# Keys by block transposes and scores on two row groups in a fused recurrence and feed-forward kernel

## The diff under test

From unit 20 on the keys no longer pass through TensorE. SyncE stores a chunk's scaled keys to memory (`k_rows`), loads them back with their 32x32 blocks moved, and VectorE turns the blocks with two transposes of 128x256 a chunk into `key_halves`, one head of each pair on partitions 0 to 47 and the other on 64 to 111. ScalarE copies only the receptances. The score matmuls take 48 rows each, on the two halves of the partitions, and the second head's scores go to the last quarter of `ps_x` in place of the unit's own bank; the mask is applied by two instructions. The block buffer of the inputs is shared with the keys, so the orders of SyncE's and GpSimd's queues are changed.

```diff
@@ -113,6 +114,7 @@
...
         kT = dec[:, 4 * H * HP:].rearrange("p (a e t) -> p a e t", a=RING, e=2)
+        key_halves = dec[:, 4 * H * HP:].rearrange("p (s a t) -> p s a t", s=RING, a=2)
         r_fac = sb("r_fac", [P, DM])
...
@@ -279,6 +285,17 @@
...
 
+        def keys_turned_at(at):
+
+            a = begins.get(at - 8)
+            if at == 2:
+                return CHUNKS_AHEAD
+            return a // PAIRS + 1 if a is not None and a % PAIRS == 0 and a // PAIRS < NC - 1 else None
+
+        def half_of(a):
+
+            return (a - LEAD) // 2
+
         def chunk_after(a):
...
@@ -291,10 +308,23 @@
...
         def blocks_turned_at(at):
-            return ended_before(at, 5)
+
+            if scores_at(at + 1) is not None:
+                return None
+            if ended_before(at, 5) is not None:
+                return ended_before(at, 5)
+            return ended_before(at, 6) if scores_at(at) is not None else None
 
         def input_at(at):
-            return ended_before(at, 6)
+            return blocks_turned_at(at - 1)
+
+        def inputs_before(at):
+
+            return TURNED_PE + sum(input_at(b) is not None for b in range(at))
+
+        def scores_place(a, e):
+
+            return ps_x[:, 3 * P:4 * P] if a >= LEAD and e else unit_bank(a)[:, (2 + e) * P:(3 + e) * P]
 
...
@@ -456,12 +486,28 @@
...
                 sp.wait_ge(y_sent, 16 * (c - TURNED_PE + 1))
-                if c > TURNED_PE:
+                sp.wait_ge(keys_turned, 2 * (min(c + 1, NC - 1) - CHUNKS_AHEAD + 1))
+                if c == NC - 1:
                     sp.wait_ge(xs_turned, c)
...
                                  src).then_inc(y_blocks_in, 16)
+
+            def send_keys(c):
+                sp.wait_ge(dec_done, c + 1)
+                if c >= CHUNKS_AHEAD + 2:
+                    sp.wait_ge(keys_turned, 2 * (c - CHUNKS_AHEAD - 1))
+                sp.dma_start(k_rows[c % 2], k_dec[:, c % 2, :, :].rearrange("p h d -> p (h d)")).then_inc(keys_sent, 16)
+
+            def load_keys(c):
+                sp.wait_ge(keys_sent, 16 * (c - CHUNKS_AHEAD + 1))
+                if c > CHUNKS_AHEAD:
+                    sp.wait_ge(xs_turned, c - 1)
+                for b in range(4):
+                    src = k_rows[c % 2].rearrange("(q t) (a b i) -> b t a q i", q=4, a=PAIRS, b=4)[b]
+                    sp.dma_start(blocks[32 * b:32 * (b + 1), :].rearrange("t (a q i) -> t a q i", a=PAIRS, q=4),
+                                 src).then_inc(key_blocks_in, 16)
 
...
@@ -538,33 +586,45 @@
...
             load_weights(6)
+            send_keys(6)
+            load_keys(6)
             load_weights(7)
...
             load_weights(9)
+            send_keys(7)
+            load_keys(7)
             load_weights(10)
...
             load_part(0)
-            send_rows(7)
-            load_blocks(7)
+            send_keys(8)
+            load_keys(8)
             for c in range(FIRST_PREP, NC):
...
                     load_chunk(c + 2)
+                send_rows(c - 1)
+                if c + 1 < NC:
+                    send_keys(c + 1)
+                load_blocks(c - 1)
+                if i:
+                    store_part(i - 1)
                 if (i + 2) % 4 == 0 and i + 2 < NPREP:
                     load_part((i + 2) // 4)
-                store_part(i)
+                if c + 1 < NC:
+                    load_keys(c + 1)
                 if c * P == FIRST[j + 1]:
                     store_y1(j - 1)
-                send_rows(c)
-                load_blocks(c)
-                store_part(i + 1)
+                store_part(i)
+            send_rows(NC - 1)
+            load_blocks(NC - 1)
+            store_part(NPREP - 1)
             load_rows(0)
...
@@ -657,6 +717,8 @@
...
                     pool.wait_ge(unit_done, PAIRS * (c - 1))
+                if c >= CHUNKS_AHEAD + 2:
+                    pool.wait_ge(keys_sent, 16 * (c - CHUNKS_AHEAD - 1))
                 if c >= CHUNKS_AHEAD:
...
@@ -828,32 +890,30 @@
...
             norm_factor(6)
+            pool.wait_ge(hlo_done, 7)
             start_bonus(7)
...
             norm_factor(7)
-            pool.wait_ge(xs_done, 8)
-            start_bonus(8)
-            weigh_bonus(8)
-            part_sums(0)
-            part_sums(1)
             for c in range(FIRST_PREP, NC):
                 i = 2 * (c - FIRST_PREP)
-                if c > FIRST_PREP:
-                    start_bonus(c)
-                    weigh_bonus(c)
+                if c < NC - 1:
+                    scale(c + 1)
+                start_bonus(c)
+                weigh_bonus(c)
+                if i:
+                    part_lo(i - 1)
+                else:
+                    part_sums(0)
+                part_sums(i + 1)
                 finish_bonus(c)
                 part_lo(i)
-                if c < NC - 1:
-                    scale(c + 1)
                 if i + 2 < NPREP:
...
                 norm_factor(c)
-                part_lo(i + 1)
-                if i + 3 < NPREP:
-                    part_sums(i + 3)
+            part_lo(NPREP - 1)
             for f in range(4):
...
@@ -926,7 +986,7 @@
...
                 src = unit_bank(a)
-                for e in range(2):
+                for e in range(2 if a < LEAD else 0):
                     rows = slice(e * HP, e * HP + D)
...
@@ -1214,6 +1274,10 @@
...
                     dve.wait_ge(unit_done, a - 1)
+                if a >= LEAD:
+                    dve.tensor_tensor(scoreT[:, a % 2, 0, :], scores_place(a, 0), mask, ALU.mult)
+                    dve.tensor_tensor(scoreT[:, a % 2, 1, :], scores_place(a, 1), mask, ALU.mult).then_inc(masked, 1)
+                    return
                 dve.tensor_tensor(scoreT[:, a % 2, :, :], unit_bank(a)[:, 2 * P:4 * P].rearrange("p (e t) -> p e t", e=2),
...
@@ -1256,6 +1320,14 @@
...
 
+            def turn_keys(c):
+                dve.wait_ge(key_blocks_in, 64 * (c - CHUNKS_AHEAD + 1))
+                for half in range(2):
+                    n = 2 * (c - CHUNKS_AHEAD) + half
+                    dve.wait_ge(scores_done, max(LEAD, LEAD + 2 * n - 4))
+                    dve.transpose(key_halves[:, n % RING, :, :].rearrange("p a t -> p (a t)"),
+                                  blocks[:, 2 * P * half:2 * P * (half + 1)]).then_inc(keys_turned, 1)
+
             def turn_blocks(c):
...
@@ -1301,8 +1373,10 @@
...
                     add_bonus(chunk_ended_at(at))
-                if ended_before(at, 1) is not None:
+                if ended_before(at, 1) is not None and at > 1:
                     normalise(ended_before(at, 1))
+                if keys_turned_at(at) is not None:
+                    turn_keys(keys_turned_at(at))
                 if blocks_turned_at(at) is not None:
...
@@ -1453,6 +1527,8 @@
...
                 silu(n)
+                if n == 0:
+                    normalise(CHUNKS_AHEAD - 1)
                 beside(3 * n + 2)
...
@@ -1544,13 +1620,20 @@
...
                     pe.wait_ge(masked, a - 2 if a < LEAD else a)
-                pe.transpose(unit_bank(a)[0:HW, 0:P], both(k_dec, c % 2, pair), ident)
+                if a < LEAD:
+                    pe.transpose(unit_bank(a)[0:HW, 0:P], both(k_dec, c % 2, pair), ident)
                 pe.transpose(unit_bank(a)[0:HW, P:2 * P], both(r_dec, c % 2, pair), ident).then_inc(turned, 1)
 
-            def scores(a):
+            def scores(a, at=0):
                 pe.wait_ge(turned_read, a + 1)
+                if a >= LEAD:
+                    pe.wait_ge(keys_turned, half_of(a) + 1)
+                    pe.wait_ge(xlo_done, inputs_before(at))
                 for e in range(2):
-                    last = pe.matmul(unit_bank(a)[:, (2 + e) * P:(3 + e) * P], kT[:, a % RING, e, :], rT[:, a % RING, :],
+                    rows = slice(e * HP, e * HP + D)
+                    keys, others = (kT[:, a % RING, e, :], rT[:, a % RING, :]) if a < LEAD else \
+                        (key_halves[rows, half_of(a) % RING, a % 2, :], rT[rows, a % RING, :])
+                    last = pe.matmul(scores_place(a, e), keys, others,
                                      start=True, stop=True, skip_group_check=True)
...
@@ -1729,7 +1812,7 @@
...
                 if scores_at(at) is not None:
-                    scores(scores_at(at))
+                    scores(scores_at(at), at)
 
...
```

More of the change, by code:

```diff
@@ L95, in fused_attention_ffn @@
         w_parts = nc.dram_tensor("w_parts", (2 * TRIPLES, P, RANK * 2 * P), f32, kind="Internal").ap()
+        k_rows = nc.dram_tensor("k_rows", (2, P, H * HP), f32, kind="Internal").ap()
         y_rows = nc.dram_tensor("y_rows", (2, P, DM), f32, kind="Internal").ap()
@@ L134, in fused_attention_ffn @@
         flag = sb("flag", [1, 1], mybir.dt.int32)
-        y_blocks = sb("y_blocks", [P, DM])
+        blocks = sb("blocks", [P, H * HP])
+        y_blocks = blocks[:, 0:DM]
         cst = sb("cst", [P, 2 * P])
@@ L241, in fused_attention_ffn @@
         y_blocks_in = sem("y_blocks_in")
```

(5 more changed lines are left out.)

## The program it belongs to

```python
for t in range(S):
    kt, vt, rt = (k[:, :, t], v[:, :, t], r[:, :, t])
    cur = np.einsum('bhd,bhe->bhde', u[None] * kt, vt)
    y[:, :, t] = np.einsum('bhd,bhde->bhe', rt, state + cur)
    state = w[None, :, :, None] * state + np.einsum('bhd,bhe->bhde', kt, vt)
# layer 1, x = y as (3072, 384)
xn = x / np.sqrt(np.mean(x * x, axis=-1, keepdims=True) + 1e-06) * rms_g
g = xn @ w_gate
x = (g / (1 + np.exp(-g))) * (xn @ w_val) @ w_out
# layer 2
gate = 1.0 / (1.0 + np.exp(-(x @ w_gate2)))
out = gate * (x @ w_val2) @ w_out2
```

## The kernel as it stood

| | before |
|---|---|
| median of 3 runs | 1010.83 us |
| profiled execution, its own time | 1010.66 us |
| its span in the trace | 1009.1 us |
| TensorE busy | 997.3 us (99%) |
| VectorE, ScalarE, GpSimd busy | 605.0, 485.7, 479.2 us |
| chain that ended last, by engine | PE 85%, issue 6%, POOL 6% |
| granted TensorE clock | 0.999 |

### One profiled run, no edit

One profiled execution on the slowest core, in us unless ns is written; L12 is line 12 of the kernel. 1 busy time (PEld: TensorE's weight loads), 2 busy tenths in 40 slices (PEclk: granted clock), 3 DMA queues, 4 the chain that ended last, 5 costly groups with the idle time before them and its releaser, 6 DMA issues.

```text
span 1009.1 us, 16966 instructions
## 1 busy us (share of the span) xinstructions
PE 997.3 (99%) x5568; PEld 909.4 (90%) x5568; DVE 605.0 (60%) x1181; ACT 485.7 (48%) x1188; POOL 479.2 (47%) x595
## 2 busy tenths in 40 slices
PE   9999999999999999999999999999999999999998
PEld 8888888888888888888888889999999999999997
DVE  7856655445445444544444546668666866686664
ACT  6644443434433434344333436557555755575552
POOL 6734355573566366546615703526352644262222
PEclk9999999999999999999999999999999999999999
DMA  8544334252435153323143568755755575556531
GB/s 195 117 102 110 94 84 113 76 135 78 111 85 136 61 133 96 103 80 109 58 130 133 185 229 259 260 160 155 250 159 160 154 254 162 159 151 212 158 94 50
DMA packets 164366, 140.11 MB, mean 139 GB/s; under 512 B 112433, under 2 KB 133810, under 8 KB 163762
## 3 DMA queue, kind: packets, MB, share of 16 engines
q1 hardware_dynamic: 163026, 138.77, 47.2%
q10 hardware_dynamic: 1248, 0.20, 0.1%
HBM read 105.12 MB, written 33.82 MB: 138 GB/s over the span
## 4 chain that ended last, share of the span: by engine, by line
PE 85%; issue 6%; POOL 6%; DVE 1%; ACT 1%; POOLq 0%; DVEq 0%; ACTq 0%
PE acc L1633 12%; PE ps_v L1597 12%; PE ps_g L1597 11%; PE acc L1705 5%; PE acc L1704 5%; PE acc L1703 5%; PE ps_t L1553 3%; PE ps_y L1575 3%; PE ps_x L1681 2%; PE ps_x L1683 2%; PE ps_x L1682 2%; PE ps_y L1683 2%; PE ps_y L1682 2%; PE ps_y L1681 2%; POOL xh L732 1%
## 5 line engine op out<-in xcount | busy, mean ns | idle before, releaser
L780 POOL TENSOR_TENSOR xh<-stage,xh 128x384 fp32r<-128x384 f32 x96 | 98.7, 1047 | 190.6 <-ACT xh L1037 189.4
L1633 PE MATMUL acc<-xh,arena 128*128 128x512 f32 x648 | 165.1, 398 | 0.8 <-DVE xh L1289 0.8
L1597 PE MATMUL ps_v<-xh,arena 128*128 128x512 f32 x648 | 164.5, 398 | 0.0
L1597 PE MATMUL ps_g<-xh,arena 128*128 128x512 f32 x648 | 164.5, 398 | 0.0
L1633 PEld LDWEIGHTS acc<-xh,arena 128*128 128x128 f32 x648 | 117.8, 188 | 23.1 <-DVE xh L1289 1.1
L1597 PEld LDWEIGHTS ps_v<-xh,arena 128*128 128x128 f32 x648 | 117.8, 188 | 22.4
L1597 PEld LDWEIGHTS ps_g<-xh,arena 128*128 128x128 f32 x648 | 117.7, 188 | 22.3
L931 ACT COPY dec<-ps_t 48x128 f32<-48x128 f32 x166 | 43.2, 260 | 167.0 <-PE ps_t L1548 166.0
L973 ACT CAST xh<-hid 128x512 fp32r<-128x512 f32 x72 | 44.6, 620 | 112.3 <-DVE hid L1284 112.1
L732 POOL TENSOR_TENSOR xh<-stage,xh 128x512 fp32r<-128x512 f32 (+1 forms) x32 | 41.3, 1291 | 119.0 <-ACT xh L1001 119.0
L1704 PE MATMUL acc<-arena,xh 128*128 128x384 f32 x276 | 92.2, 334 | 0.0
(11 more groups left out here) (257 smaller groups left out, 2377.4 us busy)
## 6 DMA issues: line engine op xcount, KB each, us to landing
arena<-w_parts SPq DMA_DIRECT2D x160, 384.0 KB, 3.4
w_parts<-xh SPq DMA_DIRECT2D x24, 512.0 KB, 2.7
raw<-in_r SPq DMA_DIRECT2D x24, 192.0 KB, 3.6
raw<-in_v SPq DMA_DIRECT2D x24, 192.0 KB, 4.0
y<-y_stage SPq DMA_DIRECT2D x6, 768.0 KB, 4.1
dec<-y SPq DMA_DIRECT2D x4, 1152.0 KB, 8.5
w_down<-xh SPq DMA_DIRECT2D x12, 384.0 KB, 2.6
arena<-w_down SPq DMA_DIRECT2D x4, 1152.0 KB, 6.3
```

What stands on the lines that cost most here:

```text
L780: pool.tensor_tensor(h_part(p, u, 1), sig[:, u, :], h_part(p, u, 0).bitcast(f32), ALU.subtract).then_inc(hlo2_done, 1)
L1597: last = pe.matmul(out_ap, lhs, rhs, start=(done == 0), stop=(done == total - 1))
L1633: last = pe.matmul(acc[m][:, 0:tokens(n)], x, z, start=(f == 0 and e == 0), stop=(f == NF - 1 and e == 2), skip_group_check=True)
```

## Measured

The kernel now needs 1.8% more time.

The changed kernel takes 1028.14 us (median of 4 runs, 1027.64 to 1029.32) against 1010.85 us before. The ratio is 1.0176, 95% interval 1.0159 to 1.0192: slower by 17.3 us.

The account below looks back on a forecast made before the run. TensorE was taken as the bound, busy 299.15 of 300 us where the change acts. The terms summed as 1010.8 - 8.4 - 8.4 + 8 + 2 = 1004 us, range 992 to 1017.

Parts of the forecast that it names:

- 76 key transposes, 0.11 us each, 8.4 us: On TensorE's queue, one key transpose removed for each of 76 units beside the blocks, 0.11 us each: 8.4 us saved.
- One pass of four saved by pairing, another 8.4 us: In a unit's scores, head 1's first pass runs beside head 0's second, saving one of four passes: 8.4 us.
- The array empties at the change of height, a third of 24 us: Around each unit's scores, switching to half height and back exposes up to 0.32 us, 24 us in all; 8 us charged.
- New waits, 2 us: Key loads and VectorE transposes mostly fit the slots; 2 us for late keys at the start and moved GpSimd work.
- The strongest way to the slow side: Both height switches empty TensorE's array fully, costing 24 us and giving 1018 us; slower as a whole had chance 0.28.

## Review

### Why the prediction was wrong

The forecast was 1004 us with 992 to 1017 as its range; the time is 1028.1. Two things make the outcome; the forecast had charged nothing for the first and 2 us for the second. The split of the scores into row groups costs 12.0 us more than it saves: with the score matmuls at full height (each then sums both heads of the unit) and all else of the change kept, the kernel took 1016.2 us. And late transfers at the start of the layer, with the stops and the lower clock that they bring, cost another 13: with the key transposes freed of their loads as well (they read a constant tile), it took 1008.1 us, and with the rows of chunk 4 ahead of other loads in SyncE's queue too, 1002.9 us. That last figure is 7.7 us under the kernel before.

- "76 key transposes, 0.11 us each, 8.4 us": right in size. Over the 57 units between 156 and 502 us of the kernel before, the turning held TensorE's queue 0.149 us a unit before the next block, and 0.030 without the key transpose. The 7.7 us agree with the 8.4 in part by luck: in that stretch the kernel of 1002.9 us gains 9.7 us on the kernel before, 6.7 in the turning and 3.2 at the borders of the chunks, while between 123 and 139 us it loses 3.7, at the wait for the input of chunk 7 told below and the half clock behind it.
- "One pass of four saved by pairing, another 8.4 us": wrong, and the first step that failed. The pairing itself is fuller than assumed, both passes of one head run beside those of the other, 0.01 us apart. But a pair holds the queue 0.20 to 0.22 us against 0.11 for a single full-height pass, so the scores went from 0.36 to 0.42 us. Why a pair takes twice as long as one pass was not found; that its weights load in the open, 0.18 us each, is only a candidate. The price of a pass was also a little high: four of 0.11 us would be 0.44, and the rows have 0.36, or 0.09 each.
- "The array empties at the change of height, a third of 24 us": a cost was there, with edges of this kind. The block ahead is longer by 0.09 us (2.16 to 2.25), and the weights of the scores are no longer loaded behind it; the block behind is longer by 0.04. These 0.13 us with the 0.06 of the scores are 0.19 us a unit, 14.4 us for 76 by the rows and 12.0 by the run; the forecast had 8 - 8.4 for the same pair of terms, or no cost. The Trainium skill, TensorEngine Tiling (Array Packing), Key Properties, says that a change of tiling mode drains TensorE. The 0.35 us idle time of weight loading ahead of the scores fits it, but does not show the array empty: the scores start at 341.71 us, before the end of the block at 341.78, and ends of matmuls are modelled in the profile. By the Trainium skill, TensorE: Matmul & The Clock Gate, Part 3: Packing small matmuls, four row tiles with 512 columns gave 3.07 times the speed; here, with two tiles, 128 columns and f32, the trace shows no gain at all.
- "New waits, 2 us": wrong by the most, 13 us in their place. The loads' latency had been compared with the slots in the steady part, where it does fit: after the fourth chunk VectorE never waits for keys again. At the start it does not. There the keys of chunk 5 are first made at 42.9 us and wanted at 46.5; those of chunk 8 are scaled behind a GpSimd operation that waits for ScalarE until 117.2; and the key loads push the store of chunk 4's rows from 46.5 to 51.8 us. By 173 us the changed kernel is 16.8 us late. In the kernel before the scaled keys went straight from GpSimd to TensorE; the way through memory took 8.3 us for chunk 8, from the store at 122.96 us to the transpose at 131.27. The first 3.65 us of it are the store, before the loads could be issued, and the forecast's terms had no store in them.
- The clock made a stop dearer than its length, and the forecast had no term for it: after 4.26 us idle the next nine matmuls took 3.97 us instead of 2.05 at a granted clock of 0.50 (1.2 GHz), and the nine after them 3.03.
- The strongest way to the slow side, named as 1018 us and so just outside the forecast's own range, had only the array in it. The measured time is a part of this way and the waits together.

Why the steady stretch keeps step although 0.19 us a unit are paid can be added up from the timelines, between 156 and 502 us of the kernel before, with 57 units in it. The blocks take 7.4 us longer and the scores 3.5; the turning takes 6.7 us less, and the first transposes of a chunk 3.2 less. Before the change these followed the work in front 0.1 to 0.6 us late at ten chunk borders, and the profile puts the longest such waits down to GpSimd's scaled keys; after it they do not. That leaves 0.8 us lost. That the new order of GpSimd's work, which scales a chunk earlier, took these 3.2 us away was argued and not tried alone. Of the same kind is the cause of a wait of 1.7 us that stands in every kernel with the change, where the next block's gate waits for the input of chunk 7: that input is turned one slot later since the second head's scores share its bank.

### What to carry to other kernels

Pairing two small matmuls on row groups between full-height ones has to earn the edges on both sides: read how long the group holds the queue from its start to the next block's, with the blocks next to it, and compare that, not the number of passes. When data moves from a direct path to one through memory, fit the latency to the first uses and to the place of its producer in an in-order queue, not to the steady rate, and look at what the new transfers stand in front of. Count the store too, and what a stop does to the clock. When one wait is removed, expect the one hidden behind it: here keys that were always there gave 6.4 of some 13 us of late transfers, and the store that had become late behind the key loads, once moved forward, another 5.2.

### What the runs showed of the hardware

Two f32 matmuls of 48 rows and 128 columns on two row groups started 0.01 us apart, and still each pair of their passes held the queue 0.20 to 0.22 us, twice the 0.11 us of one full-height pass. The weights of the first one were not loaded while the full-height block ran (load and matmul both at 341.71 us), while at full height they were loaded 0.23 us ahead. VectorE's transpose of 128x256 took 0.42 us, near the 0.4 us that had been worked out from 0.58 us for 384 columns. TensorE's granted clock was 0.50 after idle times of 4.26 and 3.4 us; after one of 1.7 us it was 0.50 in the profiled execution of one kernel and full in that of another.
